# A fused convolution and two feed-forward layers: 32x32 block turns and on-chip transfers in place of TensorE's flips, in blocks 3 to 14

**Profiler page.** The page is one execution under the profiler, slowest core; times in us unless marked ns, Lnnn a source line. Parts: engine busy times, 40 slices in busy tenths (PEclk is TensorE's granted clock), DMA queues, the critical chain, the costliest instruction groups (busy, mean ns, idle before and its releaser), DMA issues.

```text
span 1397.9 us, 20754 instructions
## 1 busy us (share of the span) xinstructions
PE 1366.4 (98%) x7134; PEld 1230.5 (88%) x7134; DVE 1167.2 (83%) x1563; ACT 1083.6 (78%) x1487; POOL 393.2 (28%) x294
## 2 busy tenths in 40 slices
PE   7878999999999999999999999999999999999999
PEld 6867898898989989989899998989998999998988
DVE  8999979889888888889788888988889888888622
ACT  5987878887787977878897787888778797787521
POOL 3544152413233240423314133240423324000000
PEclk8999999999999999999999999999999999999999
DMA  8400000000100000000000100000000000000000
GB/s 215 110 0 33 1 32 13 32 12 1 43 1 31 11 31 11 0 31 11 31 11 0 43 0 31 11 31 11 0 31 11 31 11 1 12 1 0 12 12 12
DMA packets 13186, 32.40 MB, mean 23 GB/s; under 512 B 1630, under 2 KB 7644, under 8 KB 13144
## 3 DMA queue, kind: packets, MB, share of 16 engines
q1 hardware_dynamic: 12408, 31.65, 7.4%
q10 hardware_dynamic: 736, 0.20, 0.1%
HBM read 25.55 MB, written 6.29 MB: 23 GB/s over the span
## 4 chain that ended last, share of the span: by engine, by line
PE 91%; DVE 6%; ACT 1%; DMA 1%; issue 1%; SPq 0%; POOL 0%; POOLq 0%; ACTq 0%
PE dn L930 40%; PE bank L919 10%; PE bank L920 10%; PE bank L921 10%; PE bank L924 10%; PE bank L925 10%; PE bank L940 1%; DVE num L834 1%; DVE num L847 1%; DVE num L831 1%; DVE num L853 1%; DVE den L832 1%; DVE den L842 1%; DMA num<-in_moe_w_in_dram 1%; PE bank L943 0%
## 5 line engine op out<-in xcount | busy, mean ns | idle before, releaser
L930 PE MATMUL dn<-dn_w,num 128*128 128x192 f32 x2048 | 376.9, 329 | 7.8 <-DVE num L853 7.8
L930 PEld LDWEIGHTS dn<-dn_w,num 128*128 128x128 f32 x2048 | 342.8, 192 | 14.0 <-DVE num L853 8.7
L677 ACT ACTIVATE den<-bank,coef 128x512 f32<-128x512 f32 x256 | 175.7, 686 | 164.5 <-PE bank L925 155.7
L930 PE MATMUL dn<-dn_w,glu 128*128 128x192 f32 x1536 | 279.6, 326 | 0.0
L930 PEld LDWEIGHTS dn<-dn_w,glu 128*128 128x128 f32 x1536 | 255.1, 190 | 4.2
L831 DVE TENSOR_TENSOR num<-num,bank 128x512 f32<-128x512 f32 x256 | 175.0, 683 | 86.4 <-ACT num L679 85.0
L847 DVE SCALAR_TENSOR_TENSOR num<-num,coef,seed 128x1024 f32<-128x1024 f32 x128 | 165.6, 1294 | 49.5 <-ACT seed L700 49.1
L679 ACT ACTIVATE num<-bank,coef 128x512 f32<-128x512 f32 x256 | 199.8, 780 | 0.0
L882 DVE TENSOR_TENSOR glu<-glu,bank 128x512 f32<-128x512 f32 x192 | 131.1, 683 | 75.4 <-PE bank L925 73.7
L617 POOL TENSOR_TENSOR conv<-conv,prod 128x768 f32<-128x768 f32 x70 | 128.3, 1833 | 220.0 <-DVE den L842 101.3
L834 DVE SCALAR_TENSOR_TENSOR num<-num,coef,bank 128x512 f32<-128x512 f32 x256 | 190.1, 743 | 0.0
(11 more groups left out here) (152 smaller groups left out, 2010.7 us busy)
## 6 DMA issues: line engine op xcount, KB each, us to landing
x_in<-in_x_dram SPq DMA_DIRECT2D x14, 960.0 KB
out_dram<-y_out SPq DMA_DIRECT2D x15, 384.0 KB, 2.3
w_blk<-in_weight_gen_dram SPq DMA_DIRECT2D x14, 112.0 KB, 2.0
dn_w<-in_moe_w_out_dram SPq DMA_DIRECT2D x1, 1536.0 KB, 18.4
dn_w<-in_moe_w_out_dram SPq DMA_DIRECT2D x1, 1152.0 KB, 19.6
num<-in_moe_w_in_dram SPq DMA_DIRECT2D x2, 384.0 KB
num<-in_moe_w_in_dram SPq DMA_DIRECT2D x4, 192.0 KB
x_in<-in_x_dram SPq DMA_DIRECT2D x1, 768.0 KB
```

Source lines behind the costliest of these rows:

```text
L677: act.activation(chunk(den, c % 8), h, ACT.Abs, scale=B_RAW[:, 1:2])
L930: done = pe.matmul(banks[:, j // 2, j % 2 * D:(j % 2 + 1) * D], acts[:, j * P:(j + 1) * P], w, start=first and j % 2 == 0, stop=last, skip ...
```

**Old kernel.**

- time, median of 3 runs: 1401.26 us (1400.17 to 1401.29)
- span of the profiled execution: 1397.9 us
- TensorE matmul (PE) busy: 1366.4 us, 98%
- VectorE (DVE) busy: 1167.2 us, 83%
- ScalarE (ACT) busy: 1083.6 us, 78%
- GpSimd (POOL) busy: 393.2 us, 28%
- chain that ended last: PE 91%, DVE 6%, ACT 1%, DMA 1%
- one iteration, from store to store in the steady part: 83.1 us

**Task.**

```python
# 8192 tokens (2 x 4096) of width 192, all float32
# 1. a causal convolution over 7 positions, its taps a softmax made per position and head (8 heads)
w = exp(weight_gen - max); w = w / (sum(w) + 1e-9)
x = einsum('bshk,bskhg->bshg', w, windows_of_7(x)).reshape(8192, 192)

# 2. first layer, 192 -> 2048 -> 192
h = x @ w_in
P = a[0] + a[1]*h + a[2]*h*h + a[3]*h*h*h
Q = 1.0 + abs(b[0])*abs(h) + abs(b[1])*h*h
x = (P / (Q + 1e-6)) @ w_out

# 3. second layer, 192 -> 1536 -> 192
xn = x / sqrt(mean(x*x) + 1e-6) * rms_g
g = xn @ w_gate
out = (silu(g) * (xn @ w_val)) @ w_out2
```

**Change tried.** From block 3 to block 14, TensorE's flips are left out (`transposes` and `xn_transposes` return at once). In their place VectorE transposes each 32x32 block of the rows, reading a strided view and writing `x_blocks` (a part of `stage`) or `xn_blocks` (the second half of `norm_rows`); SyncE's queue then issues 24 transfers of 32 partitions x 128 elements (16 KB each) within SBUF, which move the blocks into columns (`x_cols_a`, `x_cols_b`, `xn_cols_a`, `xn_cols_b`, parts of `stage`). ScalarE and VectorE read those columns in place of the PSUM banks, the part of 64 features with one instruction in place of two; GpSimd writes `flat` and VectorE writes `xn_t` in plain row order, the latter with one instruction in place of two. The turn of x stands between `glu 10` and `horner 11` of VectorE's program, that of the normalised rows right behind `xn`; in SyncE's queue the moves stand ahead of the load and of the store of each iteration. Waits for a flip's bank skip to the step before. One more iteration is written out ahead of the loops. Blocks 0 to 2 and block 15 keep the flips.

```diff
@@ -68,8 +68,8 @@
 x_low 0 1, x_low 1 1, py 4 2, qy 4 2, glu 0 3, qy 5 2, newton 4 2, py 5 2, glu 1 3, inverse 0 0, newton 5 2,
 horner 0 1, py 6 2, qy 6 2, horner 1 1, glu 2 3, horner 2 1, horner 3 1, newton 6 2, glu 3 3, qy 7 2, py 7 2,
 horner 4 1, glu 4 3, horner 5 1, newton 7 2, py 0 1, glu 5 3, py 1 1, qy 0 1, horner 6 1, horner 7 1,
-glu 6 3, qy 1 1, newton 0 1, glu 7 3, newton 1 1, xn 0 2, horner 8 1, horner 9 1, horner 10 1, glu 8 3,
-glu 9 3, py 2 1, qy 2 1, glu 10 3, horner 11 1, newton 2 1, qy 3 1, glu 11 3,
+glu 6 3, qy 1 1, newton 0 1, glu 7 3, newton 1 1, xn 0 2, xn_turn 0 2, horner 8 1, horner 9 1, horner 10 1, glu 8 3,
+glu 9 3, py 2 1, qy 2 1, glu 10 3, x_turn 0 0, horner 11 1, newton 2 1, qy 3 1, glu 11 3,
 """)
 
 POOL_PROGRAM = program("""
@@ -100,9 +100,9 @@
 gate 10 0 < up1 8 2, up1 10 2 < gate 8 0, value 8 0 < up1 9 2, value 9 0 < gate 9 0, value 10 0 < gate 10 0,
 down2 7 0, down1 0 2, down2 8 0, gate 11 0 < up1 10 2, up1 11 2 < value 9 0, down1 1 2, value 11 0 < value 8 0,
 down1 2 2, up1 12 2 < value 11 0, xnx 0 1 < gate 11 0, down1 3 2, down2 9 0, down1 4 2, xnx 1 1 < value 10 0,
-up1 13 2 < up1 11 2, down1 5 2, down2 10 0, up1 14 2 < xnx 0 1, xpose 0 3 < up1 12 2, up1 15 2 < xnx 1 1,
-down2 11 0, xpose 1 3 < up1 13 2, down1 6 2, gate 0 1 < up1 14 2, down1 7 2, gate 1 1 < up1 15 2,
-value 0 1 < xpose 0 3, gate 2 1 < xpose 1 3, gate 3 1 < gate 0 1,
+up1 13 2 < up1 11 2, down1 5 2, down2 10 0, up1 14 2 < xnx 0 1, up1 15 2 < xnx 1 1,
+down2 11 0, down1 6 2, gate 0 1 < up1 14 2, down1 7 2, gate 1 1 < up1 15 2,
+value 0 1 < up1 12 2, gate 2 1 < up1 13 2, gate 3 1 < gate 0 1,
 """)
 
 ACT_OPENING = opening("""
@@ -136,7 +136,7 @@
 horner 2 2, glu 3 0, newton 6 1, horner 3 2, horner 4 2, py 7 1, qy 7 1, horner 5 2, glu 4 0, newton 7 1,
 qy 0 2, py 0 2, glu 5 0, horner 6 2, py 1 2, horner 7 2, qy 1 2, glu 6 0, newton 0 2, xn 0 1, glu 7 0,
 horner 8 2, horner 9 2, newton 1 2, glu 8 0, glu 9 0, glu 10 0, horner 10 2, py 2 2, qy 2 2, newton 2 2,
-glu 11 0, horner 11 2, qy 3 2,
+glu 11 0, horner 11 2, qy 3 2, x_turn 0 3,
 """)
 
 POOL_OPENING = opening("""
@@ -150,6 +150,8 @@
 """)
 
 OPENED = 4
+
+TURNED = 3
 
 
 AT_FIRST = {
@@ -204,8 +206,9 @@
 
     for name, n, blk, _ in first:
         ops[name](blk, n)
-    iteration(OPENED)
-    with eng.Fori(OPENED + 1, last) as i:
+    for i in range(OPENED, TURNED + 3):
+        iteration(i)
+    with eng.Fori(TURNED + 3, last) as i:
         iteration(i)
     for i in range(last, last + trail + 1):
         iteration(i)
@@ -343,9 +346,33 @@
         yo_ready = sem("yo_ready")
         half_done = sem("half_done")
         yo_last = sem("yo_last")
+        x_turned, x_moved = sem("x_turned"), sem("x_moved")
+        xn_turned, xn_moved = sem("xn_turned"), sem("xn_moved")
         stored = sem("stored")
 
 
+
+        def by_engines(blk):
+
+            return isinstance(blk, int) and (blk < TURNED or blk == LAST)
+
+        def flips(blk):
+
+            return 2 * min(blk, TURNED)
+
+        x_blocks, xn_blocks = stage[:, 0, 0:ROW], norm_rows[:, ROW:2 * ROW]
+        moved = stage[:, :, :].rearrange("p a f -> p (a f)")
+        x_cols_a, x_cols_b = moved[:, ROW:ROW + T], moved[0:DB, ROW + T:ROW + 2 * T]
+        xn_cols_a, xn_cols_b = moved[:, ROW + 2 * T:ROW + 3 * T], moved[0:DB, ROW + 3 * T:ROW + 4 * T]
+        SQ = 32
+        MOVES = P // SQ * (D // SQ)
+
+        def in_blocks(rows):
+
+            return rows.rearrange("p (j f a) -> p f j a", j=SLOTS, a=SQ)
+
+        def of_blocks(tile):
+            return tile.rearrange("p (f j a) -> p f j a", j=SLOTS, a=SQ)
 
         conv_rows = conv[:, :, :]
         G, GA = D // H, DA // H
@@ -506,13 +533,43 @@
                 sp.dma_start(out_rows[:, bass.ds(i * ROW - STORE_LAG * ROW, ROW)],
                              y_out[:, :, :].rearrange("p j d -> p (j d)")).then_inc(stored, 16)
 
+            def move(blk, blocks, cols_a, cols_b, which):
+
+                landed = (x_moved, xn_moved)[which]
+                for f in range(D // SQ):
+                    cols = cols_a if f < DA // SQ else cols_b
+                    to = slice(f % (DA // SQ) * SQ, (f % (DA // SQ) + 1) * SQ)
+                    for q in range(P // SQ):
+                        sp.dma_start(cols[to, q * P:(q + 1) * P], blocks[q * SQ:(q + 1) * SQ, f * P:(f + 1) * P]).then_inc(landed, 16)
+
+            def move_x(blk):
+                wait(sp, x_turned, blk - (TURNED - 1))
+                if not isinstance(blk, int) or blk > TURNED:
+                    sp.wait_ge(x_ready, blk * 2)
+                move(blk, x_blocks, x_cols_a, x_cols_b, 0)
+
+            def move_xn(blk):
+                wait(sp, xn_turned, blk - (TURNED - 1))
+                if not isinstance(blk, int) or blk > TURNED:
+                    sp.wait_ge(xn_ready, blk * 2)
+                move(blk, xn_blocks, xn_cols_a, xn_cols_b, 1)
+
             for i in range(STORE_LAG):
                 load(i)
-            with sp.Fori(STORE_LAG, LAST - 1) as i:
+            for i in range(STORE_LAG, TURNED + 1):
                 load(i)
+                move_x(i + 1)
                 store(i)
-            for i in range(LAST - 1, LAST + STORE_LAG):
+            with sp.Fori(TURNED + 1, LAST - 1) as i:
+                move_xn(i - 1)
+                load(i)
+                move_x(i + 1)
                 store(i)
+            move_xn(LAST - 2)
+            store(LAST - 1)
+            move_xn(LAST - 1)
+            store(LAST)
+            store(LAST + 1)
 
             sp.wait_ge(yo_last, 1)
             sp.dma_start(out_rows[:, LAST * ROW + ROW // 2:LAST * ROW + ROW],
@@ -616,12 +673,19 @@
                 if k < K - 1:
                     pool.tensor_tensor(conv_rows, conv_rows, product, ALU.add).then_inc(tap_sum, 1)
                 else:
-                    wait(pool, xt_ready, blk * 2)
+                    if isinstance(blk, int) and blk <= TURNED:
+                        pool.wait_ge(xt_ready, blk * 2)
+                    else:
+                        wait(pool, x_turned, blk - TURNED)
                     done, rows = conv_heads, product.rearrange("p j (h g) -> p j h g", h=H)
-                    pool.tensor_tensor(firsts(flat, GA).rearrange("p (j h) g -> p j h g", j=SLOTS), done[:, :, :, 0:GA],
-                                       rows[:, :, :, 0:GA], ALU.add)
-                    pool.tensor_tensor(lasts(flat, G - GA).rearrange("p (j h) g -> p j h g", j=SLOTS), done[:, :, :, GA:G],
-                                       rows[:, :, :, GA:G], ALU.add).then_inc(conv_ready, 1)
+                    if by_engines(blk):
+                        head, tail = (part.rearrange("p (j h) g -> p j h g", j=SLOTS)
+                                      for part in (firsts(flat, GA), lasts(flat, G - GA)))
+                    else:
+                        head, tail = (part.rearrange("p j (h g) -> p j h g", h=H)
+                                      for part in (slots(flat[:, :])[:, :, 0:DA], slots(flat[:, :])[:, :, DA:D]))
+                    pool.tensor_tensor(head, done[:, :, :, 0:GA], rows[:, :, :, 0:GA], ALU.add)
+                    pool.tensor_tensor(tail, done[:, :, :, GA:G], rows[:, :, :, GA:G], ALU.add).then_inc(conv_ready, 1)
 
             def rms_inverse(blk, _):
                 wait(pool, ss_ready, blk + 1)
@@ -647,7 +711,14 @@
 
             def x_high(blk, part):
                 wait(act, h_ready, blk * 16)
-                wait(act, xt_ready, blk * 2 + (part + 1))
+                if not by_engines(blk):
+                    wait(act, x_moved, (blk - (TURNED - 1)) * (16 * MOVES))
+                    if part == 0:
+                        act.activation(x_ah[:, :], x_cols_a, ACT.Copy).then_inc(xt_hi, 1)
+                    else:
+                        act.activation(x_b[0:DB, :], x_cols_b, ACT.Copy).then_inc(xt_hi, 1)
+                    return
+                wait(act, xt_ready, flips(blk) + (part + 1))
                 if part == 0:
                     act.activation(x_ah[:, :], x_bank(blk, 0), ACT.Copy).then_inc(xt_hi, 1)
                 else:
@@ -710,9 +781,16 @@
                 last.then_inc(ss_ready, 1)
 
             def xn_high(blk, part):
-                wait(act, xnt_ready, blk * 2 + (part + 1))
                 wait(act, g_ready, blk * 12)
                 wait(act, v_ready, blk * 12)
+                if not by_engines(blk):
+                    wait(act, xn_moved, (blk - (TURNED - 1)) * (16 * MOVES))
+                    if part == 0:
+                        act.activation(xn_ah[:, :], xn_cols_a, ACT.Copy, scale=G_A).then_inc(xn_hi, 1)
+                    else:
+                        act.activation(xn_b[0:DB, :], xn_cols_b, ACT.Copy, scale=G_B[0:DB]).then_inc(xn_hi, 1)
+                    return
+                wait(act, xnt_ready, flips(blk) + (part + 1))
                 if part == 0:
                     act.activation(xn_ah[:, :], bank[XNX_BANK[0]][:, :], ACT.Copy, scale=G_A).then_inc(xn_hi, 1)
                 else:
```

(44 more changed lines are left out.)

**Effect.** Change in run time: +4.6%.

The changed kernel takes 1466.18 us (median of four runs, 1465.05 to 1468.66) against 1401.22 us: a ratio of 1.0465, 95% interval [1.0452, 1.0479]. It is 65 us slower.

What follows compares the result with a forecast made beforehand. The prediction took TensorE, 98% busy, to bound the kernel; removing its flips saves 15.4 us, with everything added staying off its path: 1401.3 - 15.4 = 1386 us, range 1380 to 1400.

Steps and rivals of the forecast that it cites:

- what the flips are worth: TensorE's stream: removing twelve 128x128 flips per block saves 1.3 us a block, 15.4 us over 12 blocks.
- VectorE's turns: VectorE: two added turns of 768 elements, perhaps 1 us each, fall into idle stretches of 1.91 and 2.24 us.
- landing and the normalised rows: Transfers take some 2 us to land; normalised rows in columns at about 944, ahead of TensorE's flips at 949.
- the price of an issue: One queue issues a set's 24 transfers at 0.36 us each, 8.6 us a set, from four transfers called comparable.
- each set as if it stood alone in the queue: x, turned at about 946.3, lands near 957, or 960 behind a load, before ScalarE reads it at 961.66.
- the way to the other side: At 0.69 us an issue, x lands some 10 us late, holding TensorE back: 1421 us; chance of slower 0.15.

**Why the prediction was wrong.**

**The main cause.** The 48 transfers a block cost SyncE's queue 0.63 us each, 15.1 us for the set of 24 that moves x and as much for the set of the normalised rows, which stands ahead of it. x therefore lands 19.9 us after VectorE has turned it (turned 907.04, landed 926.91), ScalarE waits 4.9 us a block for it (58.8 us in 12 blocks), and as ScalarE works in order, its last linear step is late too, with VectorE's numerator and the PSUM bank behind it. TensorE stops for 3.8 us and then runs at a granted clock of 0.50 for 5.5 us. Joining pairs of transfers, so that 12 of 64 rows issue in 7.5 us in place of 24 of 32 rows in 15.1 us, gave 1387.2 us with all of VectorE's added work still there (many columns land in the wrong place in that kernel, so it shows the time only); leaving every transfer and only moving ScalarE's copy of x three steps later gave 1416.0 us.

**The account of the 65 us.** From the first issue of the output's store to the twelfth, the time is 1195.87 - 221.17 = 974.7 us against 1130.80 - 216.00 = 914.8 us: 59.9 us, or 5.4 us a block. The first store itself is 5.2 us later, and another 0.2 us are lost behind the twelfth, together the 65.3 us between the two spans. In a block of the steady part, where the stores are 88.7 us apart and not 83.1, TensorE's next matmul starts 4.16 us after the last one before the stop where 0.23 us is usual (3.9 us lost), and the 13 matmuls from 930.88 to 936.59 take 5.71 us where 13 x 0.227 = 2.95 us is usual (2.8 us lost). With the 1.3 us forecast for the flips, 3.9 + 2.8 - 1.3 = 5.4 us of the 5.6 us are accounted for; the other 0.2 us are not.

**Right: what the flips are worth.** The forecast took 1.3 us of matmul stream a block, 15.4 us in all, and 1386 us with nothing else in the way. With the transfers joined in pairs the kernel took 1387.2 us (14.8 us less than the 1401.96 us of the kernel before beside it) and a block 1.17 us less than before.

**Right: VectorE's turns.** The two turns of a block were put at about 1 us each, in idle stretches; they take 0.98 and 0.97 us. VectorE's busy time is up by 23 us over the run, and TensorE lost nothing to it where the transfers were joined.

**Right: landing and the normalised rows.** A transfer landed 1.8 us after its issue (forecast 2). The normalised rows came about 1 us after ScalarE wanted them rather than ahead of time, but that is slack: with only them moved, and the output's tokens in swapped places, the kernel took 1394.3 us, 7.7 us less than the kernel before beside it, and TensorE had no idle time from 300 to 1200 us.

**Wrong: the price of an issue, the step on which the forecast hung.** The forecast took 0.36 us for each transfer from four loads near the start that it called comparable, 8.6 us a set. They were of 63 rows of 2304 bytes out of device memory (141.8 KB each), not of some 31 rows as it said, and not from on-chip memory to on-chip memory. In the trace of the kernel before, the same queue had also issued nine weight pieces in 5.90 us, 0.66 us each, and that row was passed over:

```profile
6.38 5.90 SPq L459 DMA_DIRECT2D num<-in_moe_w_in_dram  x9
```

Measured for the moves: 0.63 us, 15.1 us a set.

**Wrong with it: each set as if it stood alone in the queue.** Even with 0.63 us each, the set of x alone makes ScalarE wait only 0.81 us a block: with only x moved, the steady part kept its 83.14 us a block. The other 4 us of the wait come from the order in one queue: x was turned at 907.0 but its first transfer issued at 910.6, behind 24 transfers and two loads. The forecast had x land near 957, which starts its set right at the turn (946.3), or at 960 behind a load, and no set of the normalised rows ahead of it. At its own pace that held: in the changed kernel the other set starts 12.8 us before x is turned (894.22 and 907.04), and 8.6 us of issue would be through by then. At 15.1 us it isn't, so the low price brought in both errors. (With only x moved the output's tokens are swapped too, and the run took 1413.1 us in all, because x of the first moved block, whose turn is the last step of VectorE's written-out opening, made ScalarE wait 6.8 us.)

**Right in kind, wrong in size: the way to the other side.** The forecast named a pace of 0.69 us an issue as what could turn the change into a loss, and priced it at 1421 us, with a chance of 0.15 for slower. It had x some 10 us late, where ScalarE waited 4.9 us, and took 3 us a block to reach TensorE. The stop alone costs 3.9 us, and the forecast had no term for the clock, 2.8 us a block. It also leaned on ScalarE and VectorE being free a quarter of the time (22% and 17% of the span in the kernel before), but free time elsewhere in the iteration doesn't help a step that stands behind a wait: with ScalarE's copy three steps later and a 1.69 us wait left on it, TensorE still stopped for 1.43 us.

**Not a cause: x too late for TensorE.** TensorE's first matmul on x starts 12 us after x has landed (926.91 and 939.38). The wait hurts by where it stands in ScalarE's program, not by what it waits for. The Trainium skill, DMA: Bandwidth & Descriptors, section Rules for kernel authors, advises to issue a DMA early, compute, and wait on its semaphore late. The runs agree: the same transfers with the wait three steps later cost 50 us less.

**What stayed open.** Why a transfer out of device memory of 63 rows was issued in 0.36 us and these in 0.63 us was not tried; 32 or 64 rows made no difference. No kernel here joins the transfers and still puts every column in its place, and neither the set of x ahead of the other set nor a second queue was tried.

**What to carry to other kernels.**

Price many small transfers by the issue pace of the queue for that very kind, times their number, plus all that stands ahead of them in the same queue; read the pace from several rows and forecast with the worst. Then look for the step that waits for them and ask what stands behind it on the same engine: a wait ahead of work that feeds a saturated TensorE can stop it, and a long stop can cost the lower clock behind it as well, even if the data waited for are not wanted for another 12 us. Where the layout allows, put more rows into each transfer, since 32 and 64 rows cost the queue the same here, and put the waiting step as late as its consumer allows. Look for what stands ahead in the queue again when the price of an issue changes: two sets that pass each other at 0.36 us collide at 0.63.

**What the runs showed of the hardware.**

- On one queue, back-to-back transfers within SBUF were issued every 0.63 us with 32 rows of 512 bytes and with 64 rows alike, and landed 1.8 to 1.9 us after the issue.
- After a stop of 3.78 us the granted clock was 0.50 (1.2 GHz) for the next 5.5 us of unbroken matmuls, then 1.00 (2.4 GHz), which cost 2.8 us on top of 3.9 us for the stop; after a stop of 1.43 us it stayed at 1.00 in the stretch around it. By the Trainium skill, TensorE: Matmul & The Clock Gate, Part 1, the slow clock is the default and activity releases it. These rows agree: the clock was low behind the stop and rose again while the matmuls ran.
- VectorE's turn of 128x768 float32 in 32x32 blocks took 0.97 to 0.98 us, close to the 0.94 us of its product of the same 128x768.
